# Reordered early loads and lead-in, a reordered tail, and k products of the levels moved to VectorE

**Profiler page.** How to read it: one execution, slowest core, us unless ns; L and a number is a source line. 1 busy time by engine, 2 the same in 40 slices (tenths; PEclk the granted TensorE clock), 3 DMA queues, 4 the chain that set the end, 5 groups by cost and what they waited for, 6 DMA issues and landing times.

```text
span 577.8 us, 13917 instructions
## 1 busy us (share of the span) xinstructions
PE 553.9 (96%) x5966; PEld 487.6 (84%) x5966; DVE 299.7 (52%) x557; ACT 234.7 (41%) x509; POOL 101.1 (17%) x132
## 2 busy tenths in 40 slices
PE   8877999999999999999999999999999999999997
PEld 7766898898989888988899998888888888888885
DVE  6959867965693769367735677321232212312211
ACT  2663656175336535543653566212232221322122
POOL 6824330540153025103400000000000000000000
PEclk9989999999999999999999999999999999999999
DMA  7592350121002110210004700000001000010001
GB/s 204 178 249 82 92 120 3 36 47 49 7 31 60 36 34 3 61 35 4 2 8 193 299 2 1 0 1 0 1 0 56 1 1 0 2 54 1 0 1 54
DMA packets 10765, 29.03 MB, mean 50 GB/s; under 512 B 1776, under 2 KB 4688, under 8 KB 9936
## 3 DMA queue, kind: packets, MB, share of 16 engines
q1 hardware_dynamic: 10304, 27.57, 15.5%
q10 hardware_dynamic: 400, 0.58, 0.4%
HBM read 25.29 MB, written 2.36 MB: 48 GB/s over the span
## 4 chain that ended last, share of the span: by engine, by line
PE 78%; DVE 11%; issue 4%; ACT 4%; DMA 2%; POOL 0%; DVEq 0%; ACTq 0%; POOLq 0%
PE g_ps L1077 8%; PE v_ps L1077 8%; PE g_ps L1078 7%; PE g_ps L1079 7%; PE v_ps L1079 7%; PE v_ps L1078 7%; PE o_ps L1083 7%; PE o_ps L1077 4%; PE o_ps L1079 4%; PE o_ps L1078 4%; PE o_ps L1084 3%; PE a_ps L958 2%; DVE arena L742 2%; DMA arena<-k_t 2%; DVE diag L762 2%
## 5 line engine op out<-in xcount | busy, mean ns | idle before, releaser
L896 DVE TENSOR_TENSOR hid<-v_ps,hid 128x256 f32<-128x256 f32 (+1 forms) x108 | 55.4, 513 | 200.6 <-PE v_ps L1079 175.1
L696 ACT ACTIVATE h_both<-hid 128x256 fp32r<-128x256 f32 (+1 forms) x108 | 52.8, 488 | 171.8 <-DVE hid L896 171.5
L1077 PE MATMUL g_ps<-x_hi,w_hi 128*128 128x256 f32 (+1 forms) x324 | 105.4, 325 | 5.3 <-DVE x_lo L860 2.9
L1077 PE MATMUL v_ps<-x_hi,w_hi 128*128 128x256 f32 (+1 forms) x324 | 105.5, 326 | 0.0
L1078 PE MATMUL g_ps<-x_lo,w_hi 128*128 128x256 f32 (+1 forms) x324 | 103.4, 319 | 0.0
L1079 PE MATMUL g_ps<-x_hi,w_lo 128*128 128x256 f32 (+1 forms) x324 | 103.4, 319 | 0.0
L1078 PE MATMUL v_ps<-x_lo,w_hi 128*128 128x256 f32 (+1 forms) x324 | 103.3, 319 | 0.0
L1079 PE MATMUL v_ps<-x_hi,w_lo 128*128 128x256 f32 (+1 forms) x324 | 103.3, 319 | 0.0
L680 ACT ACTIVATE hid<-g_ps 128x256 f32<-128x256 f32 (+1 forms) x108 | 49.0, 454 | 126.3 <-PE g_ps L1079 125.9
L508 POOL TENSOR_TENSOR arena<-arena 112x256 f32<-112x256 f32 x82 | 76.0, 939 | 111.0 <-PE a_ps L958 93.9
L906 DVE TENSOR_TENSOR h_both<-hid,h_both 128x256 fp32r<-128x256 f32 (+1 forms) x108 | 59.9, 555 | 45.1 <-ACT h_both L696 44.8
(11 more groups left out here) (97 smaller groups left out, 687.5 us busy)
## 6 DMA issues: line engine op xcount, KB each, us to landing
x<-wts SPq DMA_DIRECT2D x18, 384.0 KB, 5.2
arena<-wts SPq DMA_DIRECT2D x6, 1152.0 KB, 11.9
arena<-w_t SPq DMA_DIRECT2D x6, 448.0 KB, 4.5
arena<-r_t SPq DMA_DIRECT2D x12, 192.0 KB, 3.7
arena<-v_s SPq DMA_DIRECT2D x6, 384.0 KB, 3.2
arena<-k_t SPq DMA_DIRECT2D x5, 448.0 KB, 5.4
out<-x SPq DMA_DIRECT2D x4, 384.0 KB, 3.4
arena<-v_first SPq DMA_DIRECT2D x2, 384.0 KB, 3.4
```

Source lines behind the costliest of these rows:

```text
L696: nc.scalar.activation(h_part(i, h_hi), hid[:, i % 2, 0:width(n)], ACT.Copy)\
L896: nc.vector.tensor_tensor(both, v_ps[:, 0:width(n)], both, ALU.mult).then_inc(hid_done, 1)
L1077: nc.tensor.matmul(o, w_hi[w][:, f], hi, start=start, stop=False)
```

**Timings so far.**

| | before |
|---|---|
| median of 3 runs | 578.63 us |
| profiled execution, its own time | 579.63 us |
| its span | 577.8 us, granted clock 0.994 |
| TensorE busy | 553.9 us (96%) |
| VectorE / ScalarE / GpSimd busy | 299.7 / 234.7 / 101.1 us |
| TensorE busy, 0 to 40 us | 32.1 us |
| TensorE busy, 400 to 560 us | 160.0 of 160 us |
| first gate matmul starts at | 36.63 us |
| share of DMA time, 25 to 40 us | 1.02 to 1.04 |
| idle of TensorE before the last down sum, released by L906 | 0.20 us |

**Task.**

```python
# B, H, S, D = 2, 8, 768, 48; all float32
for t in range(S):
    cur = einsum('bhd,bhe->bhde', u * k[t], v[t])
    y[t] = einsum('bhd,bhde->bhe', r[t], state + cur)
    state = w[t][..., None] * state + einsum('bhd,bhe->bhde', k[t], v[t])
x = y.transpose(0, 2, 1, 3).reshape(1536, 384)
x = x / sqrt(mean(x * x) + 1e-6) * rms_g
x = (silu(x @ w_gate) * (x @ w_val)) @ w_out     # 384 -> 1536 -> 384
x = ((x @ w_a) * (x @ w_b)) @ w_out2             # the same sizes
```

**Patch.** The second chunk's w is loaded early, right behind four weight loads; the first values are loaded in two paced halves, the second of them now into `ku`'s place; chunk 0 uses those halves in the state product too, so that the separate load of chunk 0's v is gone; v of chunk 1 is loaded ahead of r. In the lead-in the mean comes ahead of the k transpose, and the state product has its own slot, with the Silu table load behind it. Three high-part weight splits leave the lead-in and one low-part split does. GpSimd builds the tree of chunk 1 as soon as chunk 0's levels are done. The first doubling of w stands behind the first own-mask copy on VectorE. From chunk 2 on VectorE makes the k products too. At the tail the next-to-last step issues no down sum, and the last issues two.

```diff
@@ -64,9 +64,10 @@
 
 STEADY = dict(diag=(9, None), r_flat=(13, 13), k_token=15, kt_copy=(15, 16), attend=18, evict=(18, 19),
               sums=(19, 21), s_update=22, mean=22, inverse=23, newton=25, norm=27, split=28, bonus=33)
-FIRST = dict(diag=(9, None), r_flat=(None, None), k_token=17, kt_copy=(19, 19), attend=16, evict=(17, 18),
+FIRST = dict(diag=(9, None), r_flat=(None, None), k_token=19, kt_copy=(21, 21), state=22, attend=16, evict=(17, 18),
              sums=(None, None), s_update=29, mean=18, inverse=20, newton=22, norm=24, split=25, bonus=29)
 LATER = 1
+K_ON_VECTOR = 2
 SECOND_DIAG = 11
 
 WARM_FIRST, WARM_LEVEL, WARM_TAIL, WARM_BETWEEN = 16, 3, 0, 8
@@ -104,10 +105,11 @@
 
 ORDER2 = sorted(range(NSTEPS), key=free_step)
 
-EARLY_HI = {0: (0, 1, 2, 3), 14: (4,), 15: (5,), 21: (6,), 30: (7, 8)}
-EARLY_LO = {13: (0, 1, 2, 3, 4, 5)}
-FIRST_HI = {0: (9, 10), 1: (11,), 2: (12,), 5: (13,), 6: (14,), 7: (15,), 8: (16,), 9: (17,)}
-FIRST_LO = {0: (6, 7), **{j: (j + 7,) for j in range(1, NSTEPS - 7)}}
+EARLY_HI = {0: (0, 1, 2, 3), 17: (4,), 19: (5,)}
+EARLY_LO = {13: (0, 1, 2, 3), 28: (4,)}
+FIRST_HI = {0: (6, 7), 1: (8, 9), 2: (10,), 5: (11, 12), 6: (13,), 7: (14, 15), 8: (16,), 9: (17,)}
+FIRST_LO = {0: (5,), 1: (6,), 2: (7,), 3: (8,), 4: (9, 10), 5: (11,), 6: (12, 13), 7: (14,), 8: (15,), 9: (16,),
+            10: (17,)}
 
 
 def h_slots():
@@ -141,6 +143,15 @@
         odd = [i for i in range(T) if i // L % 2]
         cols.append(s % T // L == t[:, odd] // L - 1)
     return np.concatenate(cols, 1).astype(np.float32)
+
+
+def downs_at(i):
+
+    if i == NSTEP - 2:
+        return []
+    if i == NSTEP - 1:
+        return [i - 2, i - 1]
+    return [i - 1] if i else []
 
 
 def place_of(n, k):
@@ -211,7 +222,7 @@
         raw1 = x2[:, :, :].rearrange("p k t -> p (k t)").rearrange("p (z a f) -> p z a f", a=2, f=DM)
         raw2 = arena.rearrange("p (z a f) -> p z a f", a=2, f=DM)
         v_wide = [place[name][:, 0:B * DM].rearrange("p (c k h f) -> p c k h f", c=B, k=KD, h=2)
-                  for name in ("flat", "xr")]
+                  for name in ("flat", "ku")]
 
         g_ps = psum("g_ps", [P, 512])
         v_ps = psum("v_ps", [P, 512])
@@ -381,14 +392,15 @@
 
         @block.sync
         def _(sp):
-            def load_wr(q):
+            def load_w(q):
+
                 if q:
-
                     sp.wait_ge(r_upd, r_update_n(q - 1, 0, B - 1))
                     sp.wait_ge(k_upd, update_n(q - 1, 0, B - 1))
-                    sp.wait_ge(tree_done, NL * q)
-                if q:
-                    sp.dma_start(ww, w_t[q]).then_inc(w_in, 16)
+                    sp.wait_ge(tree_done, NL * (q - 1) + 1)
+                sp.dma_start(ww, w_t[q]).then_inc(w_in, 16)
+
+            def load_r(q):
                 if q > 1:
                     sp.wait_ge(r_flat_done, chunk_n(q - 2, B - 1))
                 elif q:
@@ -398,15 +410,13 @@
                         sp.wait_ge(zeroed, 1)
                     sp.dma_start(rr[HALF[half], half], r_t[q, half * D:(half + 1) * D])\
                       .then_inc(r_in, 16)
-                if q == 0:
-                    sp.dma_start(ww, w_t[q]).then_inc(w_in, 16)
 
             def load_k(q):
                 sp.wait_ge(kt_done, chunk_n(q - 1, B - 1))
                 sp.dma_start(kk, k_t[q]).then_inc(k_in, 16)
 
             def load_v(q):
-                if q:
+                if q > 1:
                     sp.wait_ge(y_done, chunk_n(q - 1, B - 1))
                     sp.wait_ge(u_done, chunk_n(q - 1, B - 1))
                 sp.dma_start(vv, v_s[q]).then_inc(v_in, 16)
@@ -428,35 +438,42 @@
                 sp.dma_start(raw1[:, s % RAW_SLOTS], wts1[s // 3, :, s % 3].rearrange("p (a f) -> p a f", a=2))\
                   .then_inc(raw1_in[s], 16)
 
-            load_wr(0)
+            load_r(0)
+            load_w(0)
             sp.wait_ge(k_in, 16)
             sp.wait_ge(w_in, 16)
             for s in range(RAW_SLOTS - 2):
                 raw_load(s)
             sp.dma_start(gcol[:], g_col).then_inc(g_in, 16)
-            sp.wait_ge(lev_done, level_n(0, NM - 1, B - 1))
-            for part in range(2):
-                sp.dma_start(v_wide[part], v_first[:, part]).then_inc(v_first_in[part], 16)
-            for s in range(RAW_SLOTS - 2, RAW_SLOTS):
-                raw_load(s)
-            load_v(0)
-            load_wr(1)
+            sp.wait_ge(raw1_in[RAW_SLOTS - 3], 16)
+            load_w(1)
+            sp.dma_start(v_wide[0], v_first[:, 0]).then_inc(v_first_in[0], 16)
+            sp.wait_ge(w_in, 32)
+            sp.wait_ge(lev_done, level_n(0, 0, B - 1))
+            sp.dma_start(v_wide[1], v_first[:, 1]).then_inc(v_first_in[1], 16)
+            sp.wait_ge(v_first_in[0], 16)
+            raw_load(RAW_SLOTS - 2)
+            sp.wait_ge(v_first_in[1], 16)
+            raw_load(RAW_SLOTS - 1)
+            sp.wait_ge(raw1_in[RAW_SLOTS - 2], 16)
+            load_v(1)
+            load_r(1)
             for s in range(RAW_SLOTS, RAW_SLOTS + 3):
                 raw_load(s)
             load_k(1)
-            raw_load(RAW_SLOTS + 3)
-            load_v(1)
-            for s in range(RAW_SLOTS + 4, NSTEPS):
+            for s in range(RAW_SLOTS + 3, NSTEPS):
                 raw_load(s)
             for q in range(1, NQ):
                 if q + 1 < NQ:
-                    load_wr(q + 1)
+                    load_w(q + 1)
+                    load_r(q + 1)
                     load_k(q + 1)
                 repack(q)
                 if q + 1 < NQ:
                     load_v(q + 1)
 
             sp.wait_ge(xlo_done, KD * NQ)
+            sp.wait_ge(tree_done, NL * NQ)
             for t in range(NSTEPS // 3):
                 z = t * 3 * STEP_W
                 sp.dma_start(arena[:, z:z + 3 * STEP_W], wts2[t].rearrange("p s f -> p (s f)"))\
@@ -487,7 +504,7 @@
                 L = LEVELS[n]
                 if n:
                     pool.wait_ge(tree_done, q * NL + n)
-                if q and L == LEVELS[-1]:
+                if q > 1 and L == LEVELS[-1]:
                     pool.wait_ge(s_upd, chunk_n(q - 1, B - 1))
                 double_products(nc.gpsimd, L).then_inc(tree_done, 1)
 
@@ -495,6 +512,8 @@
 
                 pool.wait_ge(w_in, 16 * (q + 1))
                 pool.wait_ge(r_upd, r_update_n(q, 0, 0) - 1)
+                if q > K_ON_VECTOR:
+                    pool.wait_ge(k_upd, update_n(q - 1, NL - 1, B - 1))
                 for n in range(NL):
                     tree_step(q, n)
 
@@ -513,15 +532,17 @@
                     tree_step(0, li)
                 for c in range(B):
                     update_k(0, li, c)
-            pool.wait_ge(k_upd, update_n(0, NL - 1, B - 1))
-            pool.wait_ge(y_done, B)
+            build_tree(1)
+            pool.wait_ge(tree_done, 2 * NL)
+            pool.wait_ge(u_done, B)
             nc.gpsimd.memset(place["flat"][ROWB // 2:ROWB], 0.0).then_inc(pool_set, 1)
             pool.wait_ge(pool_set, 4)
             for q in range(1, NQ):
-                build_tree(q)
+                if q > 1:
+                    build_tree(q)
                 for li in range(NL):
                     for c in range(B):
-                        if q < NQ - 1 or li < NL - 1:
+                        if q < K_ON_VECTOR:
                             update_k(q, li, c)
 
 
@@ -607,13 +628,13 @@
                     if q:
                         evict(q, c)
                     square(q, c)
+                if q == 0 and k == plan(q)["state"]:
+                    nc.scalar.activation(hid[:, 0, 0:1], ones[:, 0:1], ACT.Silu)
                 if k == plan(q)["bonus"] and q < NQ - 1:
                     bonus_k(q + 1)
                 if k == plan(q)["inverse"]:
                     act.wait_ge(ms_read, q + 1)
                     nc.scalar.activation(square_sum, inv, ACT.Abs_reciprocal_sqrt).then_inc(root_done, 1)
-                    if q == 0:
-                        nc.scalar.activation(hid[:, 0, 0:1], ones[:, 0:1], ACT.Silu)
                 if k in range(plan(q)["split"], plan(q)["split"] + KD):
                     split_x_hi(q, k - plan(q)["split"])
 
@@ -624,6 +645,8 @@
                     act.wait_ge(lev_done, level_n(q - 1, 0, B - 1))
                 else:
                     act.wait_ge(u_in, 16)
+                if q == 1:
+                    act.wait_ge(u_done, B)
                 for p in range(PAIRS if q else PAIRS // 2):
                     last = nc.scalar.activation(ku[:, p:B * PAIRS:PAIRS, :], kk[:, p:B * PAIRS:PAIRS, :],
                                                 ACT.Copy, scale=ucol[:, p:p + 1])
@@ -727,9 +750,6 @@
                 last = nc.vector.tensor_scalar(ku[:, p:B * PAIRS:PAIRS, :], kk[:, p:B * PAIRS:PAIRS, :],
                                                ucol[:, p:p + 1], None, ALU.mult)
             last.then_inc(ku_first, 1)
-            dve.wait_ge(w_in, 16)
-            double_products(nc.vector, LEVELS[0]).then_inc(tree_done, 1)
-
```

(32 more changed lines are left out.)

**After the run.** Change in run time: -0.42%.

| | before | after |
|---|---|---|
| median of 20 runs each | 578.95 us (577.51 to 582.54) | 576.88 us (576.04 to 578.51) |
| ratio, 95% interval | | 0.9958 [0.9944, 0.9972] |
| profiled execution, its own time | 579.63 us | 576.27 us |
| its span, granted clock | 577.8 us, 0.994 | 574.5 us, 0.994 |

The kernel became faster by 0.42%, 0.0042 x 578.95 = 2.4 us. The two profiled executions differ by more, 579.63 - 576.27 = 3.36 us: of before, one from above its median; of after, one of the faster ones. So the traces show where time moved, and the ratio shows how much the kernel gains in a usual execution.

What follows compares the result with a forecast made beforehand. The prediction took TensorE to set the end outside the lead-in; from 578.6 us it took 4 for the lead-in, 0 for the k products and 0.4 for the tail, giving 574.2 us, range 571.8 to 576.8.

Steps and rivals of the forecast that it cites:

- TensorE sets the end outside the lead-in: Whole kernel: TensorE is full from the third hundred microseconds on, so the change pays through an earlier, smoother start.
- The first gate sum starts 3 to 4 us earlier: Lead-in, first step: the first gate matmul, at 36.63 before, was estimated to start 3 to 4 us earlier.
- k lands near 35: Lead-in: the second chunk's k was estimated to land near 35 us in place of 39.9.
- the second step's gate sum comes at 38.5, 5 us earlier: Lead-in, second step: its first gate matmul was estimated at about 38.5 us, 5 us earlier than 43.47.
- 0.9 for one more low-part split in the first steps: First steps, where VectorE is full: one more low-part split falls there, a cost of about 0.9 us.
- Net 4 as the usual gain of the lead-in: Lead-in: earlier start set against the added low-part split, counted as a net gain of 4 us.
- The k products cost 0: VectorE, 54 more products: faster r products save about 0.6, two k products cost about 0.7; counted 0, within 1 us.
- The way to the other side: K products: GpSimd does not stretch r products, TensorE waits 2.7 us in each of four chunks, 585 us; chance of slower 0.06.
- Two down sums at the end give 0.4: Tail: two down sums at the end hide the last hidden tile's chain, a gain of about 0.4 us.

**Why the prediction was right in direction and too large in size.**

The main cause of the gain is that the second chunk's k lands earlier. Before, its load took 11.1 us from issue and landed at 39.87. ScalarE makes the bonus product (u times k) of it, and behind that stood two weight splits and only then the Silu of the first step, so VectorE sat idle for 4.42 us:

```profile
43.36 0.42 DVE L896 TENSOR_TENSOR hid<-v_ps,hid 128x256 f32<-128x256 f32 x1 [4.42 <-ACT hid L680]
```

After, the load takes 6.6 us and the bonus product starts at 36.88. With k held back to 39.55 (its load issued only when one more weight load had landed) and everything else as changed, the kernel took 578.42 us, ratio to before 0.9986 [0.9976, 0.9997], against 0.9958 [0.9944, 0.9972] with k early. The difference, 0.0028 x 578.95 = 1.6 us, is about two thirds of the 2.4 us, and the intervals do not overlap. In the traces 2.38 of the 4.26 us that the second item had gained were gone.

Step by step, as the forecast had them ("lead" is how much earlier than in the trace of before something starts):

- **TensorE sets the end outside the lead-in, so that a gain at the start arrives at the end.** Right. With the new loads and lead-in alone, a lead of 3.09 us at the second item is still 2.95 at the end.
- **The first gate sum starts 3 to 4 us earlier.** Wrong: 36.66 against 36.63. The low part of x was ready at 34.67, only 1.8 earlier. GpSimd's tree for the next chunk now runs beside the low-part splits on VectorE, and four of them took 5.33 us, 1.33 each, where before six took 5.60, 0.93 each:

```profile
25.25 5.60 DVE L375 TENSOR_TENSOR w_lo<-x,w_hi 128x768 fp32r<-128x768 f32 x6
```

  Then the state product, now waiting 2.17 us for its copy, and 16 warming matmuls (products of ones, issued ahead of the first gate sum) stood in front of the sum; they took 3.17 us, where they took 2.05 before. That this step failed hardly cost the total: without the warming products the first sum started at 35.13, at the lower clock, and the second item came no earlier (94.61 against 94.11). In a further execution, with two weight splits back ahead of the Silu, the first sum started at 35.32 at the full clock, and TensorE then waited 0.42 us for the bonus product: k's path was as long.
- **k lands near 35, and the second step's gate sum comes at 38.5, 5 us earlier; against that 0.9 for one more low-part split in the first steps; net 4.** The net came out at 4.26 in the profiled execution, but two terms missed and made up for each other, which is luck. The first is the lead of the second gate sum: k came at 36.88, the sum at 40.75, 2.72 earlier and not 5. The second is the low-part split. The first step holds one in place of two, and VectorE, which sets the pace here, needs 7.45 us from taking up the second step's levels to the third step's gate sum, where before it needed 8.05. The rows of before and then of after:

```profile
43.70 0.44 DVE L753 COPY_PREDICATED diag<-consts,a_ps 128x256 f32<-128x256 uint32 x1
...
47.03 2.37 DVE L375 TENSOR_TENSOR w_lo<-x,w_hi 128x768 fp32r<-128x768 f32 x2
```

```profile
39.96 0.46 DVE L781 COPY_PREDICATED diag<-consts,a_ps 128x256 f32<-128x256 uint32 x1 [0.39 <-PE a_ps L991]
...
43.56 0.95 DVE L386 TENSOR_TENSOR w_lo<-x,w_hi 128x768 fp32r<-128x768 f32 x1
```

  So the lead is 43.70 - 39.96 = 3.74 where VectorE takes up the levels, 0.60 more at the third gate sum (4.34), and 0.08 less at the second item: the split that moved to later steps cost next to nothing there. Of the 1.42 us that the missing split gives, 0.8 is lost again to the four r products of this stretch, which took 3.85 us in place of 3.05.
- **Net 4 as the usual gain of the lead-in.** It was met in one execution only. Two other executions of the same lead-in (with the k products on GpSimd) had 2.99 and 3.09, and with the lead-in alone the kernel's ratio is 0.9948, which is 0.0052 x 579.25 = 3.0 us.
- **The k products cost 0, since the r products get faster.** The balance of busy time was nearly right: VectorE's busy time in the window of chunk 2's levels rose only from 20.65 to 20.87 us. But the time cost was 1.3 us in the traces, and this is another mis-sized term. The mean r product of that chunk fell from 0.90 to 0.69, 0.2 each and not 0.3 (before, after, and with the k products back on GpSimd):

```profile
L742 DVE TENSOR_TENSOR arena<-arena 112x512 f32<-112x512 f32 x14 | 12.4, 896 | 0.2
L762 DVE TENSOR_TENSOR arena<-arena 112x512 f32<-112x512 f32 x14 | 9.7, 693 | 0.0
L762 DVE TENSOR_TENSOR arena<-arena 112x512 f32<-112x512 f32 x14 | 12.4, 894 | 0.2
```

  A k product starts the next instruction 0.33 after its own start: two of each make a level 2 x 0.33 - 2 x 0.2 = 0.26 longer, an estimate from these rows. Where the levels follow closely TensorE waits for it:

```profile
160.87 0.46 PE L991 MATMUL a_ps<-arena 112*32 112x32 f32 x32
161.67 0.46 PE L991 MATMUL a_ps<-arena 112*32 112x32 f32 x32 [0.34 <-DVE diag L790]
```

  This is TensorE of the changed kernel in the third step of item 2; with the k products back on GpSimd the same 64 matmuls run in one stretch:

```profile
161.97 0.76 PE L991 MATMUL a_ps<-arena 112*32 112x32 f32 x64
```

  The lead shrinks in the third and fourth step of items 1 to 4. The loss over these items is 1.26 to 1.38 us in five kernels with the k products on VectorE and 0.10 to 0.14 in two without. The ratios alone do not resolve it: 0.9958 [0.9944, 0.9972] with them on VectorE and 0.9947 [0.9927, 0.9968] with them on GpSimd.
- **The way to the other side, 2.7 us of waiting in each of four chunks.** It did not come: GpSimd is what stretches the r products. In the same level the r product takes 1.11 us beside GpSimd's and 0.68 with GpSimd quiet. The Trainium skill, SBUF — State Buffer, section SBUF: two separate sides, says that a GpSimd operation that reads SBUF and a VectorE operation with two SBUF inputs take a shared port pair for a whole instruction and the other waits. Both the r products (1.11 against 0.68) and the low-part splits (1.33 against 0.93) agree in direction.
- **Two down sums at the end give 0.4.** Right, 0.5: from item 5 to the end the lead grows by 0.48 to 0.51 in six kernels with the new order and by 0.00 in the one with the old.

The sum that the runs support: 3.0 to 3.1 for the lead-in in a usual execution, -1.3 for the k products, 0.5 for the tail, about 2.3 us, with 2.4 measured by the ratio. The first term is of two traces and a ratio, the others are of traces alone, so the agreement to 0.1 is closer than the noise warrants. The forecast was 574.2 us from a time before of 578.63; the ratio on that time gives 0.9958 x 578.63 = 576.2, inside the range up to 576.8, and the median of 576.88 was measured beside a time before of 578.95.

Some things stay open. What makes the same lead-in vary by 1.3 us between executions was not tried. The traces place most of it ahead of the bonus product and the splits: the first of the y products starts at 25.13 in the changed kernel and at 26.80 and 26.16 in the two executions that gained 2.99 and 3.09. In the first of the two, TensorE paused for 1.29 us in the middle of a group of 16 matmuls, and the profile names nothing that it waited for:

```profile
24.17 0.31 PE L999 MATMUL a_ps<-arena 112*32 112x64 f32 x6 [1.29 <-issue]
```

Of the 1.88 us that stay with k held back, about 1.0 goes with the two weight splits that no longer stand ahead of the Silu, by the rows, but with k early those splits are worth only 0.28, so the shares do not add. And the parts of the new loads (w early, the first values in halves, one load of v gone) were not tried one by one.

**What to carry to other kernels.**

When a load is late, look at how long it stood from issue to landing (11.1 us for 448 KB) and at what is queued around it, and move or drop some of that: k's earlier landing gave about 1.6 of the 2.4 us here, though its issue came 1.6 us later. Then judge each improvement by a milestone behind the next join of paths. Starting the first sum 1.5 us earlier, by leaving out the warming products, made the second item 0.50 us later, and taking two splits out of the way was worth only 0.28 there, because another path was as long. And when work moves to an engine with an equal sum of busy time, price it in the steps where that engine releases the critical one, not over the window. Last, one trace is one execution: the same lead-in gained 4.26, 2.99 and 3.09 us in three of them.

**What the runs showed of the hardware.**

- GpSimd's tree of products, run beside low-part splits on VectorE (128x768, two SBUF inputs), stretched those from 0.93 to 1.33 us each. Before the change the same tree ran later, from 32.26, beside the products behind the mean, and it had stretched one of those, so moving GpSimd's work shifted the cost and did not only add one. Before and after:

```profile
32.31 1.27 DVE L839 TENSOR_TENSOR arena<-arena 128x256 f32<-128x256 f32 x1
32.02 0.42 DVE L872 TENSOR_TENSOR arena<-arena 128x256 f32<-128x256 f32 x1
```

- Warming products can themselves run at the lower clock. The same 16 matmuls on ones took 3.17 us in the changed kernel and 2.05 in another execution of the same lead-in (k products on GpSimd), with the first sum at 36.66 and 36.83. The windows show why (stretch, length, busy us of PE, PEld, DVE, ACT, POOL, granted clock, DMA share, GB/s). Changed kernel:

```profile
30.00:32.40 2.40, 0.27 (x3) 0.06 (x1) 1.88 (x4) 1.28 (x3) 1.80 (x4) 1.00 0.88 320
32.40:36.60 4.20, 4.16 (x47) 4.07 (x48) 3.80 (x12) 2.52 (x5) 0.94 (x1) 0.59 0.81 222
```

  The kernel with the k products on GpSimd:

```profile
34.10:36.80 2.70, 2.64 (x48) 2.59 (x49) 2.45 (x9) 2.11 (x5) 0.94 (x1) 1.00 0.94 286
```

  In the first, TensorE had waited 2.17 us, and the granted clock was 0.59 in the stretch of state product and warming; in the second it had waited 2.21 us and the clock was 1.00. Over the six kernels with this lead-in and the warming products the 16 matmuls took 2.05 us twice and 2.87, 3.17, 3.66 and 3.68 in the others, behind nearly the same wait each time (2.17 to 2.21 us), so the wait alone does not tell. In all six the gate and value sums behind them ran at 0.12 us a matmul, apart from the first one and from waits for x. Without warming the clock was 0.50 all through the first sums, with 0.21 us a matmul. In the kernel before the warming products ran at 2.05 us, but TensorE then waited 2.88 us, and the first sums ran at a granted clock of 0.50, with 0.21 us a matmul:

```profile
36.90:40.20 3.30, 3.30 (x16) 3.04 (x16) 1.88 (x5) 0.73 (x2) 0.20 (x1) 0.50 1.03 288
```

  The Trainium skill, TensorE: Matmul & The Clock Gate, Part 1, gives 1.2 and 2.4 GHz as the two levels; 0.21 and 0.12 us a matmul of 256 columns agree with them.
- A 112x256 product costs VectorE 0.42 us by its row, but the next instruction starts 0.33 after its start; GpSimd takes 0.67 for it when undisturbed.
